# Two turns of a fused attention and feed-forward kernel in another order: slots, products, sums and PSUM banks

## The diff under test

Six things of the order change, and no arithmetic beside them.

- The 34 attention slots behind the first one are spread evenly over all fronts and backs of block 0 up to and with the fronts of C's first group. Before, 28 were spread over B's, and the last six stood in pairs: two ahead of the last backs of B, two behind them, two in C's first fronts.
- The backs of B's last but one group stand behind the last group's fronts, right ahead of that group's own backs.
- In C, the product ("hidden") and its rest of block 0 come one chunk sooner. Behind a set of C's strips, products and rests of the pair are laid over the next five chunks, where most of them stood inside the set.
- The sums of x are made in the order T1, T2, T3, T4 in C (before: T1, T3, T2, T4), T2 into a spare piece of `scratch`, and they enter GpSimd's list at the second back product of the pair's block 2, where before they entered at the fourth.
- The fronts of C's group 3 go into two banks of `att_ps` where they went to `ffn_ps`, and wait for other things.
- B's sums are split six chunks later, and the low rest of a slot's x is made one slot later in the early stretch.

```diff
--- before.py
+++ after.py
@@ -843,7 +843,7 @@
     STRIPS = (("A11", "B11", 0), ("S2", "T2", 1), ("A12", "B21", 0), ("S3", "T3", 1), ("S1", "T1", 2),
               ("A22", "T4", 1), ("S4", "B22", 2))
     N_STRIPS, N_MIXES = len(STRIPS), 5
-    T_ORDER = ("T1", "T3", "T2", "T4")
+    T_ORDER = {"B": ("T1", "T3", "T2", "T4"), "C": ("T1", "T2", "T3", "T4")}
 
     TILE = {(0, 1): 3, (0, 2): 1, (1, 1): 0, (1, 2): 2}
     ROLE = {(0, 1): 0, (1, 1): 1, (0, 2): 2}
@@ -913,7 +913,7 @@
             elif g[0] == "B":
                 emit(chunk, [("silu", h)] if part == 0 else [("hidden", h), ("rest", h)])
             else:
-                emit(chunk, [("relu", h)], [], [("hidden", h)], [("rest", h)])
+                emit(chunk, [("relu", h)], [("hidden", h)], [("rest", h)])
         elif what == "back":
             emit(chunk, [("evac", key)])
         else:
@@ -933,15 +933,20 @@
                        5: [mixes[3], ("hidden", h21)], 6: [mixes[4], ("rest", h22)]}[i]
                 emit(chunk, now, *([[("hidden", h12), ("rest", h21)], [("rest", h12)]] if i == 6 else []))
             else:
-                now = {2: [("relu", h11)], 3: [mixes[1], ("hidden", h11)],
-                       4: [mixes[2], ("relu", h22), ("rest", h11)], 5: [mixes[3], ("hidden", h22), ("relu", h21)],
-                       6: [mixes[4], ("relu", h12), ("hidden", h21), ("rest", h22)]}[i]
-                emit(chunk, now, *([[("hidden", h12), ("rest", h21)], [("rest", h12)]] if i == 6 else []))
-
-
+                now = {2: [("relu", h11)], 3: [mixes[1]], 4: [mixes[2], ("relu", h22), ("hidden", h11)],
+                       5: [mixes[3], ("relu", h21), ("rest", h11)], 6: [mixes[4], ("relu", h12), ("hidden", h22)]}[i]
+                emit(chunk, now, *([[("hidden", h21)], [("rest", h22)], [("hidden", h12)], [("rest", h21)], [("rest", h12)]]
+                                   if i == 6 else []))
+
+
+    late_rest = []
     for w in range(early + LAG):
-        rest = emit_slot(slot(w, 0, early))
-        plan.extend(rest)
+        item = slot(w, 0, early)
+        rest = emit_slot(item)
+        plan.extend(late_rest)
+        late_rest = rest
+        if (item[1][3] or 0) == early - 1:
+            plan.extend(rest)
     emit_slot(slot(early, early, n_units))
 
 
@@ -949,57 +954,51 @@
     for n, g in enumerate(groups_b):
         for f in range(F):
             part_one += fronts(g, f)
-            if f == 0 and n:
+            if f == 0 and n and g != last_b:
                 part_one += backs(groups_b[n - 1])
+
+
+    part_one += backs(groups_b[-2]) + backs(last_b)
+    turn_at = len(part_one) - 1
+    part_one += fronts(groups_c[0], 0) + fronts(groups_c[0], 1)
     next_w = early + 1
-    last_w = n_units + LAG - 1
-    at_join, at_turn, after_turn = 2, 2, 2
-    n_spread = last_w + 1 - next_w - at_join - at_turn - after_turn
+    n_spread = n_units + LAG - next_w
     placed = 0
+    low_next = []
     for n, chunk in enumerate(part_one):
         what, key = chunk
         slots_here = []
         while placed < n_spread and (placed + 1) * len(part_one) <= n_spread * (n + 1):
             slots_here.append(slot(next_w, early, n_units))
             placed, next_w = placed + 1, next_w + 1
+        if n == turn_at and not slots_here:
+            slots_here.append(slot(next_w, early, n_units))
+            placed, next_w = placed + 1, next_w + 1
         now, later = [], []
         if what == "back":
-            now = [("evac", key)]
+            now = [("evac", key)] + low_next
+            low_next = []
+            if key[0] == last_b:
+                now.append(("x2", (single, key[2])))
+                low_next = [("x2_rest", (single, key[2]))]
+                if n == turn_at:
+                    now += low_next
+                    low_next = []
         elif key[3] == 1:
             h = (key[0], key[1], single)
-            if key[2] == 0:
+            if key[0][0] == "C":
+                now, later = [("relu", h)], [("hidden", h), ("rest", h)]
+            elif key[2] == 0:
                 later = [("silu", h)]
             else:
                 now, later = [("hidden", h)], [("rest", h)]
         plan.append(chunk)
         plan += now
-        if n == len(part_one) - 1:
-            plan += later
-            later = []
         for item in slots_here:
             rest = emit_slot(item)
             plan += later
             later = rest
         plan += later
-    for n in range(at_join):
-        plan += emit_slot(slot(next_w, early, n_units))
-        next_w += 1
-    for chunk in backs(last_b):
-        emit_chunk(chunk)
-        d = chunk[1][2]
-        plan.append(("x2", (single, d)))
-        if d:
-            plan.append(("x2_rest", (single, d - 1)))
-    plan.append(("x2_rest", (single, d)))
-    for n in range(at_turn):
-        plan += emit_slot(slot(next_w, early, n_units))
-        next_w += 1
-    first_c = fronts(groups_c[0], 0) + fronts(groups_c[0], 1)
-    for n, chunk in enumerate(first_c):
-        emit_chunk(chunk)
-        if n % 2 == 1:
-            plan += emit_slot(slot(next_w, early, n_units))
-            next_w += 1
 
     def parts_of_sums(stage):
 
@@ -1014,7 +1013,7 @@
             + fronts(groups_c[2], 0) + fronts(groups_c[2], 1) + backs(groups_c[1]))
     for n, chunk in enumerate(fill):
         emit_chunk(chunk)
-        if steps:
+        if n >= 6 and steps:
             plan += steps.pop(0)
 
     for n, g in enumerate(pair_b):
@@ -1258,8 +1257,8 @@
                 next_job += 1
     late_jobs = jobs[next_job:]
 
-    turn_at = plan_at["back", (pair_b[-1], pair[1], n_k - 1)]
-    n = next(n for n, job in enumerate(late_jobs) if ready_at(job) > turn_at)
+    turn_at = plan_at["back", (pair_b[-1], pair[1], half_k - 1)]
+    n = next(n for n, job in enumerate(late_jobs) if ready_at(job) >= turn_at)
     late_jobs[n:n] = [("tsum", ("C", n, kk)) for n in range(4) for kk in range(half_k)]
     slot_of_job = {job: n for n, here in enumerate(in_slot) for job in here}
 
@@ -1328,6 +1327,7 @@
 
 
         low, high = slice(0, half_k), slice(half_k, n_k)
+        t2_sum = scratch[:, late + n_k * TB:late + (n_k + half_k) * TB].rearrange("p (a n) -> p a n", n=TB)
         x11, x21 = acc[:, 4:4 + half_k, :], acc[:, 4 + half_k:8, :]
         quarters = {"B": (x11, x21, x2_sb[:, low, :], x2_sb[:, high, :]),
                     "C": (x11, x21, acc[:, 8:8 + half_k, :], acc[:, 8 + half_k:12, :])}
@@ -1381,7 +1381,7 @@
             return n - 2 if n <= last else n - 1
 
         def front_ps(g, f, part):
-            return bank(ffn_ps, part if g[0] == "B" else f)
+            return bank(ffn_ps, part) if g[0] == "B" else bank(att_ps if g == groups_c[3] else ffn_ps, f)
 
         def strip_ps(m, role):
 
@@ -1504,7 +1504,7 @@
         def sum_sb(stage, n):
 
             q11, q21, q12, q22 = quarters[stage]
-            return (q11, q12, q22, q21)[n]
+            return {"T1": q11, "T2": q22 if stage == "B" else t2_sum, "T3": q12, "T4": q21}[T_ORDER[stage][n]]
 
         def slot_of_raw(r):
 
@@ -1663,27 +1663,29 @@
 
             def pair_sum(stage, n, m):
 
+                name = T_ORDER[stage][n]
                 if stage == "B":
                     at = (slice(None), slice(None), block_cols(m))
-                    if n == 0:
+                    if name == "T1":
                         pool.wait_ge(xcopy_done, 2 * m + 2)
                         pool.wait_ge(xlo_done, x_rests_until(quads_t + 2 * m))
-                    elif n == 2:
+                    elif name == "T2":
                         pool.wait_ge(xlo_done, x_rests_until(quads_t + 2 * m + 1))
                 else:
                     at = (slice(None), m, slice(None))
-                    if n == 0:
+                    if name == "T1":
                         pool.wait_ge(x2lo_done, x2_no[pair[0], m])
                         pool.wait_ge(evac_done, evac_no[pair_b[-1], pair[1], m])
-                    elif n == 1:
+                    elif name == "T2":
                         pool.wait_ge(evac_done, evac_no[pair_b[-1], pair[1], half_k + m])
-                    else:
-                        pool.wait_ge(x2lo_done, x2_no[pair[1] if n == 2 else pair[0], half_k + m])
+                    elif name == "T4":
+                        pool.wait_ge(x2lo_done, x2_no[pair[0], half_k + m])
                 if n:
                     pool.wait_ge(tsum_done, tsum_no[stage, n - 1, m])
                 q11, q21, q12, q22 = (q[at] for q in quarters[stage])
-                a, b, where = ((q12, q11, q11), (q22, q12, q12), (q22, q11, q22), (q21, q22, q21))[n]
-                pool.tensor_tensor(where, a, b, ALU.subtract).then_inc(tsum_done, 1)
+                t1, t2 = (sum_sb(stage, T_ORDER[stage].index(t))[at] for t in ("T1", "T2"))
+                a, b = {"T1": (q12, q11), "T2": (q22, t1), "T3": (q22, q12), "T4": (q21, t2)}[name]
+                pool.tensor_tensor(sum_sb(stage, n)[at], a, b, ALU.subtract).then_inc(tsum_done, 1)
 
```

(17 more changed lines are left out.)

## The computation

```python
def _attn_ref(q, k, v, n_sink, window):      # 2 x 8 heads x 768 x 64; n_sink 4, window 128
    scores = scale * np.matmul(q, k.transpose(0, 1, 3, 2))
    keep = is_sink | in_window                # first 4 keys, and the last 128
    a = softmax of scores where keep, else -1e9
    return np.matmul(a, v)

def _moe_ref(x, w_gate, w_val, w_out):       # x 1536 x 512, d_ff 1536
    g = x @ w_gate
    silu = g * (1.0 / (1.0 + np.exp(-g)))
    return silu * (x @ w_val) @ w_out

def _moe2_ref(x, w_in, w_out, alpha):        # d_ff 2048
    h = x @ w_in
    g = np.maximum(h, 0.0) + alpha * np.minimum(h, 0.0)
    return g @ w_out

x = attention output as 1536 x 512
return _moe2_ref(_moe_ref(x, ...), ...)
```

## Where the time went without the edit

| | before |
|---|---|
| time, median of 3 runs | 694.41 us (694.12 to 694.51) |
| profiled execution, its own time | 693.78 us |
| span in the profile | 691.8 us |
| PE busy | 641.2 us, 93%, x3072 matmuls |
| PEld busy | 494.6 us |
| POOL busy | 439.7 us, 64% |
| DVE busy | 407.4 us, 59% |
| ACT busy | 261.4 us, 38% |
| mean granted TensorE clock | 0.978 |

### Profiler output for the unedited kernel

The page is one execution under the profiler, slowest core; times in us unless marked ns, Lnnn a source line. Parts: engine busy times, 40 slices in busy tenths (PEclk is TensorE's granted clock), DMA queues, the critical chain, the costliest instruction groups (busy, mean ns, idle before and its releaser), DMA issues. The chain is left out here.

```text
span 691.8 us, 9471 instructions
## 1 busy us (share of the span) xinstructions
PE 641.2 (93%) x3072; PEld 494.6 (71%) x3072; DVE 407.4 (59%) x696; ACT 261.4 (38%) x597; POOL 439.7 (64%) x592
## 2 busy tenths in 40 slices
PE   8789999899968899999999999895998999999998
PEld 5457666677646588788787878674776787788886
DVE  5744544545646664655646464577767665746465
ACT  4546554464544541212212130324524423325250
POOL 7746767676774588999879574469976865430000
PEclk9999999999988999999999999998999999999999
DMA  8242223410222100121101321010111111000004
GB/s 283 94 138 92 88 97 108 138 46 33 92 62 62 46 31 32 62 66 56 62 31 62 91 63 61 0 47 15 62 61 62 46 46 62 0 1 1 0 1 182
DMA packets 28816, 44.62 MB, mean 64 GB/s; under 512 B 2817, under 2 KB 8961, under 8 KB 28769
## 3 DMA queue, kind: packets, MB, share of 16 engines
q1 hardware_dynamic: 28624, 43.76, 19.9%
q10 hardware_dynamic: 144, 0.26, 0.2%
HBM read 40.87 MB, written 3.15 MB: 64 GB/s over the span
## 5 line engine op out<-in xcount | busy, mean ns | idle before, releaser
L1634 POOL TENSOR_TENSOR w_lo<-raw_weights,w_hi 128x512 fp32r<-128x512 f32 (+1 forms) x124 | 147.0, 1185 | 9.9
L1633 POOL CAST w_hi<-raw_weights 128x512 fp32r<-128x512 f32 (+1 forms) x124 | 77.1, 622 | 61.5 <-PE ffn_ps L1936 25.6
L2277 DVE TENSOR_TENSOR scratch<-ffn_ps,scratch 128x512 f32<-128x512 f32 x112 | 76.4, 686 | 46.8 <-PE ffn_ps L1936 46.3
L1853 PE MATMUL ffn_ps<-x_hi,w_hi 128*128 128x512 f32 x160 | 65.6, 410 | 6.3 <-DVE h_lo L2268 3.2
L1712 POOL TENSOR_TENSOR scratch<-scratch,inv 128x264 f32<-128x264 f32 (+1 forms) x48 | 30.5, 635 | 56.7 <-DVE inv L2150 56.5
L1662 POOL TENSOR_TENSOR w_lo<-part_sum,w_hi 128x256 fp32r<-128x256 f32 x80 | 59.6, 745 | 6.4
L1853 PE MATMUL ffn_ps<-x_lo,w_hi 128*128 128x512 f32 x160 | 63.3, 395 | 0.0
L1853 PE MATMUL ffn_ps<-x_hi,w_lo 128*128 128x512 f32 x160 | 63.3, 395 | 0.0
L1936 PE MATMUL ffn_ps<-h_hi,w_hi 128*128 128x512 f32 x128 | 51.8, 405 | 2.5 <-DVE scratch L2277 2.5
L1910 PE MATMUL att_ps<-t_hi,w_hi 128*128 128x512 f32 x112 | 45.2, 404 | 8.5 <-issue 6.2
L1936 PE MATMUL ffn_ps<-h_lo,w_hi 128*128 128x512 f32 x128 | 50.8, 397 | 0.0
(11 more groups left out here) (200 smaller groups left out, 1583.9 us busy)
## 6 DMA issues: line engine op xcount, KB each, us to landing
raw_weights<-pieces SPq DMA_DIRECT2D x118, 256.0 KB, 2.7
k_sb<-kt SPq DMA_DIRECT2D x12, 264.0 KB, 3.6
v_sb<-vt SPq DMA_DIRECT2D x12, 256.0 KB, 2.7
out<-scratch SPq DMA_DIRECT2D x12, 256.0 KB, 2.0
q_sb<-qt SPq DMA_DIRECT2D x11, 256.0 KB, 3.6
scratch<-vs SPq DMA_DIRECT2D x1, 384.0 KB, 5.4
q_sb<-qt ACTq DMA_DIRECT2D x1, 256.0 KB, 2.9
alpha<-alpha_t SPq DMA_DIRECT2D x1, 8.0 KB, 6.6
```

The lines of the kernel that those rows point to most:

```text
L1633: chain(pool.tensor_copy(hi, raw[:, r % n_raw, at]))
L1634: last = pool.tensor_tensor(lo, raw[:, r % n_raw, at], hi.bitcast(F32), ALU.subtract)
L1853: last = pe.matmul(ps, w_parts[a][:, block_cols(kk)], x_parts(kk)[b], start=kk == 0 and (a, b) == (0, 0), stop=kk == n_k - 1 and (a, b) == ...
L2277: ins = dve.tensor_tensor(total, back_ps(key), total, ALU.add)
```

## Measured

The kernel now needs 5.1% less time.

| | before | after |
|---|---|---|
| time, median | 694.46 us | 660.54 us (658.04 to 661.20) |
| ratio to before | 1 | 0.9489, 95% interval 0.9441 to 0.9538 |
| span in the profile | 691.8 us | 656.1 us |
| PE busy | 641.2 us | 628.2 us |
| PE idle (span less busy) | 50.6 us | 27.9 us |

The profiled execution of after, 658.04 us, is the fastest of its four, so some 2 us of the 35.7 us between the two spans are the spread between executions.

A forecast was written before the change was run, and what follows sets the result against it. TensorE was taken to bound the kernel, working 641.2 of 691.8 us, so only gaps and slow stretches could go. Sum: 694.4 - 10 + 4 - 4 - 7 - 1 = 676.4, plus 1.6 for new waits: 678.0 us, range 671 to 687.

The forecast's parts named there:

- Six more slots in the dense stretch: Attention slots added where block 0's work is already dense: charged 4 us against the gain.
- The first turn: Block 0's turn at 196 to 250 us: spread slots, later backs and an earlier product take away 10 of 14 us.
- Another bank for the fronts of C3: At the second turn, fronts start without waiting for the last rests: 4 us in all, 3.2 us idle plus low clock.
- The sums of x sooner and T2 second: At the second turn, GpSimd's sums begin some 8 us sooner, the awaited one second: 7 of 7.7 us lost go.
- The weight splits put behind the sums: GpSimd's weight splits, moved behind its sums at the second turn, had room; no time charged.
- Products spread behind a set: In the pair's strips of C, products spread behind a set give 1 us.
- 1.6 us added for new waits at the turn: Allowance of 1.6 us for new waits at the turn, added to the sum of 676.4 us.
- The strongest way to a slower kernel: Slots between 60 and 250 us pile up on ScalarE and VectorE, splits starve strips: about 697 us; slower 0.05.

## Review

### Why the time fell by twice what was forecast

The direction was right and the size was not: 33.9 us by the medians for 16.4 us forecast. The main cause of the gain is the order of each engine's list: VectorE and ScalarE take their work in a fixed order, and ahead of something that TensorE needed soon stood work that it needed later, or an item that itself had to wait. Put back one part at a time, the change loses most of its gain. With block 0's turn from B to C and the spread of the slots as before, the kernel took 670.47 us for 660.54: there TensorE waited 5.2 us for the exponentials of one of the slots that stood in pairs, behind a product and a rest on VectorE. With the pair's products put back inside their sets (the seven strips of one group) it took 666.92 us. The later rest of block 0's x alone takes the kernel before from 694.5 to 687.75 us.

By place, forecast and measured, the second by the two traces: ahead of block 0's first front 0 and 6.0 us; from there to the pair's first strip 6 (10 for the turn less 4 for the slots) and 12.7; the pair's turn from B to C 11 and 8.8; the pair's groups C1 to C5 1 and 7.8; elsewhere 0 and 0.6; and 1.6 us of new waits were set against all this. So the steps that failed are a term that was left out, the price of the denser slots, and a term sized at 1 us that came out at 7.8.

- **The early rest of x, left out of the sum.** The description of the change names it, and the sum had no term for it. It brought 6.0 us ahead of block 0's first front, and alone 6.8 us by the medians: VectorE waited four times, 4.8 us in all, for ScalarE's rounding, with the next slot's maximum and spread behind it. Now it waits once, 1.5 us. The clock there went from 0.93 to 1.00 as TensorE's gaps shortened. The prediction has no row of the first 50 us, where TensorE was idle for 9.5 us.
- **Six more slots in the dense stretch, charged 4 us.** The charge doesn't show. From block 0's first front to B's sixth group only two of the six came to lie, and that stretch took 123.2 us before and 123.5 us after, with TensorE idle 7.6 and 6.2 us in it. With the old spread put back, the kernel was 1.7 us ahead by then, which is the most that these two can cost. The others lie in the turn, which got shorter all the same.
- **The first turn, 10 of 14 us counted.** The mechanism was right, the size low: the stretch from B's sixth group to the pair's first strip went from 84.1 to 71.1 us, 13.0 us, though it still has 4.7 us of loss at the splitting of B's sums (15.6 us where the kernel before took 10.9 for the same work). With the old turn put back, 18 us of it read 12.44 us busy at a clock of 0.72, where the kernel before has 12.45. Two units moved out of this stretch into the one before it, so idle and busy time are to be taken over both: 8.0 of the 12.7 us are idle time and 4.7 us busy time for the same matmuls.
- **Another bank for the fronts of C3, 4 us.** Right in kind and near in size: the stretch from these fronts to the pair's C0 fell by 5.2 us. With the old bank alone the wait of 3.2 us was back, the kernel was 4.3 us behind at C's first strip and 3.0 us at the end.
- **The sums of x sooner and T2 second, 7 us.** Too high: the 6.2 us wait went, and the stretch of the pair's C0 fell by only 3.6 us, since other waits took its place. The sums were ready 2 us ahead of C's first strip, and still TensorE stood 1.4 and 3.2 us: for ScalarE's copy, and for a mix that VectorE had behind the split of one of the sums. With the old order and place put back the wait was 7.2 us and the loss in the trace 2.7 us. The weight splits put behind the sums did have room, as said: TensorE's matmuls wait 0.5 us for them in all.
- **Products spread behind a set, 1 us.** Low by 6.8 us: the strips and backs of C1 to C5 went from 110.9 to 103.1 us. What was missed is that TensorE stood in each set's backs, before a bank that VectorE had not emptied, because products and rests were ahead of the evacuation. The waits of before show it (3.6 + 1.7 + 0.9 us between 350 and 600 us), and it recurs with each set: from start to start of the matmuls, over the pace of 0.23 us, the five sets lose 7.7 us before and 0.3 us after.
- **1.6 us added for new waits at the turn** had no row behind it. New waits did come, of 2.4, 1.4 and 3.2 us; they are inside the measured stretches above.

The strongest way to a slower kernel, denser slots that pile up and weight splits that starve the strips, did not happen: the slots' stretch kept its length, and TensorE's matmuls waited 0.5 us for split weights in all.

What stays open: the parts measured one by one by medians (6.8 for the rest of x, 9.9 for the turn, 6.4 for the products, 1.6 for the sums, 2.1 for the bank) make 26.8 of the 33.9 us; the last two are within the spread of the executions. By the traces, at the last back product, they make 5.2 + 11.4 + 10.1 + 2.7 + 3.0 = 32.4 of 35.8 us, of which 1.8 us are a longer stretch at low clock that the products can't have caused, so 30.6 us. The profiled execution of the changed kernel is its fastest, which raises the four parts that are taken against it. The parts need not add up either, since a wait that is taken away can uncover another. At the first turn the slots, the backs and the product were put back together, and so were the place and the order of C's sums; what each is worth alone was not tried, nor what block 0's product one chunk sooner is worth in the later groups of C. The stretch of B's pair between (254.9 to 433.2 us) is 0.1 us apart in the two kernels and has no part in the gain. Nor was it tried to take the splits of the sums away from ahead of the mixes.

A page of the Trainium skill bears on the splits that held up the mix. The GPSIMD Engine Reference, section 1, Specifications, says that GpSimd shares its SBUF interfaces with VectorE, with contention for, among others, VectorE's instructions that have two inputs in SBUF. The trace agrees: VectorE's subtraction of a sum's rounded part, both inputs in SBUF, took between 0.68 and 1.79 us. In the changed kernel 81 of its 128x512 instructions with two inputs in SBUF can be read one by one. The 16 that no GpSimd instruction overlapped took 0.67 to 0.69 us; of the 65 that one overlapped, 30 took over 0.9 us. Those with an input in PSUM never took over 0.70 us, overlapped or not.

### To carry to other kernels

With in-order engines, look in each engine's list for work that waits on another engine and ask what stands behind it; moving the waiting item one place back was worth 6.8 of 694 us here. Read every stretch in which the bottleneck engine is idle or its clock is low against each line of the change, the smallest and earliest too, and count a wait that recurs once for each time it recurs. Price a wait of TensorE from start to start of its matmuls and with the clock that follows, since the idle column leaves out part of it; and where one of several waits for the same data is removed, price the next one in line before crediting the whole.

### What the hardware showed that was not expected

- Half of one gain was the clock. Ahead of block 0's first front TensorE's busy time fell from 38.15 to 35.18 us for the same 253 matmuls, with the granted clock at 0.93 and 1.00. In the kernel before, TensorE had been busy 4.21 and 4.66 us of the two 6 us stretches ahead of the fall (18 to 30 us) and the gap right at it was 1.46 us; the next 6 us had a clock of 0.72.
- The same waits can leave the clock up or bring it down. In the changed kernel the clock falls to 1.2 GHz for 8 matmuls behind the waits of 1.4 and 3.2 us in C0's strips. With the fronts of C3 in their old banks the same two waits left it at 1.00, and the stretch from C0's first strip to C1's took 20.4 us where it takes 21.9:

```profile
447.40:467.80 20.40, 15.79 (x68) 12.15 (x66) 16.98 (x23) 11.86 (x20) 18.91 (x23) 1.00 0.18 51
```

- At full clock a 128x512 matmul behind a wait takes 0.47 to 0.51 us by the profile and the next one starts 0.30 to 0.35 us after it, where 0.23 us is the pace: some 0.1 us for each wait beside the wait itself.
